# Attention for half of a pair's queries at a time, weight rows of 8 KB per partition in the last stage, three banks for the last block's sums, output rows by twos

**Trace summary.** The page is one execution under the profiler, slowest core; times in us unless marked ns, Lnnn a source line. Parts: engine busy times, 40 slices in busy tenths (PEclk is TensorE's granted clock), DMA queues, the critical chain, the costliest instruction groups (busy, mean ns, idle before and its releaser), DMA issues.

```text
span 1818.8 us, 32015 instructions
## 1 busy us (share of the span) xinstructions
PE 1765.1 (97%) x13337; PEld 1303.0 (72%) x13337; DVE 1021.6 (56%) x1291; ACT 781.7 (43%) x1163; POOL 427.1 (23%) x326
## 2 busy tenths in 40 slices
PE   7999999999999999999999999999999999999895
PEld 5777777777765778777777777777777777777364
DVE  6677777677754455555555555555555555555211
ACT  3444444444445545444444444444444444444101
POOL 3778777777770000000000000000000000000000
PEclk9999999999999999999999999999999999999967
DMA  9622131131006444444444443444444434545998
GB/s 270 158 63 56 41 79 41 40 79 41 20 9 215 145 150 155 135 151 137 141 139 140 139 150 128 151 135 144 139 140 139 144 135 139 184 164 191 368 387 304
DMA packets 178815, 258.59 MB, mean 142 GB/s; under 512 B 46704, under 2 KB 65136, under 8 KB 178032
## 3 DMA queue, kind: packets, MB, share of 16 engines
q1 hardware_dynamic: 178672, 256.54, 44.0%
HBM read 251.79 MB, written 9.96 MB: 144 GB/s over the span
## 4 chain that ended last, share of the span: by engine, by line
PE 60%; DMA 3%; ACT 2%; DVE 2%; SPq 2%; issue 1%; DVEq 0%
PE ring L1008 42%; PE ring L1018 6%; PE ring L1030 4%; PE pv L1065 3%; DMA wring<-in_moe_w_dram 2%; SPq L893 2%; DVE w_lo L1304 1%; ACT w_hi L1197 1%; PE ring L920 1%; PE ring L931 1%; DMA xraw<-in_moe_w_dram 1%; PE ring L1116 1%; PE ring L1065 0%; ACT hring L1204 0%; DMA out_dram<-wring 0%
## 5 line engine op out<-in xcount | busy, mean ns | idle before, releaser
L1008 PE MATMUL ring<-w_hi,x_split 128*128 128x512 f32 x2304 | 790.7, 404 | 3.3 <-DVE w_lo L1304 2.5
L1008 PEld LDWEIGHTS ring<-w_hi,x_split 128*128 128x128 f32 x2304 | 432.8, 188 | 116.6 <-issue 24.6
L1008 PE MATMUL ring<-w_lo,x_split 128*128 128x512 f32 x1152 | 449.9, 391 | 0.0
L1304 DVE TENSOR_TENSOR w_lo<-w_raw,w_hi 128x1024 fp32r<-128x1024 f32 x288 | 356.6, 1239 | 154.9 <-ACT w_hi L1197 154.9
L1242 ACT ACTIVATE wring<-ring,pw 128x512 f32<-128x512 f32 x218 | 149.9, 688 | 435.9 <-PE ring L1008 435.9
L1346 DVE COPY h_t<-ring 128x512 f32<-128x512 f32 x288 | 199.2, 692 | 237.0 <-PE ring L1018 236.8
L562 POOL TENSOR_TENSOR acc<-acc,pt 128x576 f32<-128x576 f32 x217 | 307.3, 1416 | 73.1 <-ACT pt L423 59.1
L1197 ACT ACTIVATE w_hi<-w_raw 128x1024 fp32r<-128x1024 f32 x288 | 302.2, 1049 | 0.0
L496 DVE TENSOR_REDUCE neg_part<-ring 116x2 f32<-116x768 f32 (+1 forms) x240 | 223.1, 947 | 99.4 <-PE ring L304 95.1
L423 ACT ACTIVATE pt<-ring 128x576 f32<-128x576 f32 x288 | 181.8, 650 | 225.0 <-PE ring L321 225.0
L1485 POOL TENSOR_TENSOR x_split<-xraw,x_split 128x512 fp32r<-128x512 f32 (+1 forms) x20 | 23.5, 1179 | 980.5 <-ACT x_split L1189 980.5
(11 more groups left out here) (218 smaller groups left out, 1771.7 us busy)
## 6 DMA issues: line engine op xcount, KB each, us to landing
w_raw<-in_moe_w_dram SPq DMA_DIRECT2D x288, 512.0 KB, 3.5
wring<-in_moe_w_dram SPq DMA_DIRECT2D x37, 1024.0 KB, 12.6
xraw<-in_moe_w_dram SPq DMA_DIRECT2D x10, 1024.0 KB, 14.6
q_raw<-in_q_dram SPq DMA_DIRECT2D x32, 288.0 KB, 5.6
v_raw<-in_v_dram SPq DMA_DIRECT2D x16, 576.0 KB, 4.3
k_raw<-in_k_dram SPq DMA_DIRECT2D x30, 288.0 KB, 7.2
hring<-in_moe_w_dram SPq DMA_DIRECT2D x6, 1024.0 KB, 14.5
spare<-in_moe_w_dram SPq DMA_DIRECT2D x5, 1024.0 KB, 16.5
```

The lines of the kernel that those rows point to most:

```text
L1008: last = pe.matmul(h_ps[n % 3][:, :], a[:, k, toks], w[:, k, :], start=(k == 0 and m == 0), stop=(k == DK - 1 and m == 2))
L1304: dve.tensor_tensor(w1_lo[v % 2][:, 2 * c:2 * c + 2, :], w1_raw[:, 2 * (p % RAWS):2 * (p % RAWS) + 2, :], w1_hi[v % 2][:, 2 * c:2 * c + 2, ...
```

**Starting point.**

| | before |
|---|---|
| three runs | 1818.91, 1819.76, 1820.73 us |
| profiled execution | 1820.6 us, of which the span from first to last instruction is 1818.8 us |
| mean granted TensorE clock | 0.982 |
| busy PE, DVE, ACT, POOL | 97%, 56%, 43%, 23% |
| HBM read | 251.79 MB |

**Reference program.**

```
q_pool = mean of each two neighbouring queries           # 4 x 8 heads, 576 queries, 1152 keys, D = 64
attn   = softmax(q_pool k^T / sqrt(64)) v                # 32 heads
x      = attn with the heads side by side                # 2304 tokens x 512
# first mixture: 8 experts, all used by all tokens
P      = exp(x @ w_gate - max); 8 rounds of dividing by row sums and by column sums
out    = sum over e of P[:, e] * (relu(x @ w1[e]) @ w2[e])      # w1 512x1024, w2 1024x512
# second mixture: 32 slots, 4 per expert
d      = softmax over tokens of out @ phi;   c = softmax over slots of out @ phi
slot_in  = d^T @ out
slot_out = relu(slot_in[e] @ s_w1[e]) @ s_w2[e]
result = c @ slot_out                                    # 2304 x 512
```

**Modification.**

**Attention.** The nine periods of a pair become two halves. In each half all of its items that go through the ring come first, natural tile and score step by turns (8 natural tiles in the first half, 7 in the second, 9 score steps in each), then `turn_max`, a `turn`, `add_keys` of the half before, and then all nine value steps. `pt` has 9 buffers in place of 8. DVE's, ACT's and GpSimd's programs follow the same order. `add_keys` of a half now comes one half later, and it waits for ACT to have kept the maxima that the `turn_max` ahead of it has put in the same bank.

```diff
-    PTS = 8
+    PTS = 9
-    PERIODS = STEPS // 2
+    NAT_HALF = [0, 8, NATS]
+    FIRST_HALF = 4
+    def row_phase(n):
+        made = [("nat", p, i) for p, i in nats_at(n)]
+        steps = [("s", n // 2, KT * (n % 2) + j) for j in range(KT)]
+        first = [steps.pop(0), ("turn", 1, 1)] if n == 0 else []
+        mixed = [x for pair in zip(made, steps) for x in pair]
+        both = min(len(made), len(steps))
+        return first + mixed + made[both:] + steps[both:]
 # TensorE
-            for p in range(PAIRS):
-                for r in range(PERIODS):
-                    for kind, a, n in row_phase(p, r):
-                        put(kind, a, n)
-                    if max_at(p, r):
-                        turn_max(*max_at(p, r))
-                    for s in products_at(p, r):
-                        times_v(p, s)
-                    if sum_at(p, r) is not None:
-                        add_keys(sum_at(p, r))
+            for n in range(LAST_HALF + 1):
+                for kind, a, i in row_phase(n):
+                    put(kind, a, i)
+                if n < LAST_HALF:
+                    turn_max((n + 1) // 2, (n + 1) % 2)
+                for _, a, i in turn_at(n):
+                    turn(a, i)
+                if n >= 1:
+                    add_keys(n - 1)
+                for j in range(KT):
+                    times_v(n // 2, KT * (n % 2) + j)
 # add_keys(n)
-                if n < LAST_HALF:
-                    pe.wait_ge(row_kept, n + 2)
+                if n < LAST_HALF - 1:
+                    pe.wait_ge(row_kept, n + 3)
```

**Last block.** Its sums go through three banks, and PE waits for DVE's add of the first ahead of the fourth alone:

```diff
             for q in range(QUADS):
-                product(NB - 1, q, h_ps[q % 2])
+                if q >= 3:
+                    pe.wait_ge(g_added, QUADS * (NB - 1) + q - 2)
+                product(NB - 1, q, h_ps[q % 3])
                 if q == 1:
                     turn_c(NB - 1)
-                if q + 2 < QUADS:
-                    pe.wait_ge(g_added, QUADS * (NB - 1) + q + 1)
```

```diff
+    w2_rows = w2.rearrange("e (u p j) d -> e u p j d", p=P, u=HALVES)
-    s_w1_u = s_w1.rearrange("e (k p) (n f) -> e n p k f", p=P, n=2)
-    s_w2_u = s_w2.rearrange("e (n j p) d -> e n p j d", p=P, n=2)
+    s_w1_rows = s_w1.rearrange("e (p n k) (u f) -> e n p k u f", p=P, n=2, u=HALVES)
+    s_w2_rows = s_w2.rearrange("e (n p j) d -> e n p j d", p=P, n=2)
+        def each_fourth(row, j):
+            return row.rearrange("p (n j) -> p j n", j=FB)[:, j, :]
+                if k == LOADS - 1:
+                    sp.dma_start(place[:, 0:FB // 2, :], rows[:, 0:FB // 2, :]).then_inc(arrived, 16)
+                    sp.dma_start(place[:, FB // 2:FB, :], rows[:, FB // 2:FB, :]).then_inc(last_in, 16)
 # first_product(e), n-th load
-                    if e > 0:
-                        pe.wait_ge(part_kept[n], e)
-                    for k in range(DK):
-                        last = pe.matmul(h_ps[n][k * SLOTS:(k + 1) * SLOTS, :], si_t[:, k, :], weights[:, k, :], start=True, stop=True)
+                    if e > 0 and n == 0:
+                        for u in range(2):
+                            pe.wait_ge(part_kept[u], e)
+                    for k in (2 * n, 2 * n + 1):
+                        for u in range(2):
+                            last = pe.matmul(h_ps[u][k * SLOTS:(k + 1) * SLOTS, :], si_t[:, k, :], weights[:, 2 * (k % 2) + u, :], start=True, stop=True)
 # turn_parts(e)
-                    last = pe.matmul(t_ps[e % 2][:, j * PER_E:(j + 1) * PER_E], part(e, j // 4)[:, j % 4 * P:(j % 4 + 1) * P],
+                    last = pe.matmul(t_ps[e % 2][:, j * PER_E:(j + 1) * PER_E], each_fourth(part(e, j // FB), j % FB),
```

```diff
-                sp.dma_start(out[AT_ONCE * r * P:AT_ONCE * (r + 1) * P, :].rearrange("(t p) d -> p t d", p=P), stage(r)).then_inc(o_out[r % STAGES], 16)
+                sp.dma_start(out[AT_ONCE * r * P:AT_ONCE * (r + 1) * P, :].rearrange("(p t) d -> p t d", p=P), stage(r)).then_inc(o_out[r % STAGES], 16)
```

More of the change, by code:

```diff
@@ L183, in attention @@
         added_last = sem("added_last")
-        LAST_HALF = 2 * PAIRS - 1
         def buffer(kind, p, n):
@@ L440, in _ @@
             keep_row(0, 0)
-            for p in range(PAIRS):
-                for r in range(PERIODS):
-                    for kind, a, n in row_phase(p, r):
-                        if kind == "s":
-                            exponentials(a, n)
-                            if n == KT:
-                                keep_o(2 * p)
-                        if kind == "turn":
-                            split(a, n)
-                    if max_at(p, r):
-                        keep_row(*max_at(p, r))
-                keep_o(2 * p + 1)
+            for n in range(LAST_HALF + 1):
+                for kind, a, i in row_phase(n):
+                    if kind == "s":
+                        exponentials(a, i)
+                    if kind == "turn":
+                        split(a, i)
+                if n < LAST_HALF:
+                    keep_row((n + 1) // 2, (n + 1) % 2)
+                for _, a, i in turn_at(n):
+                    split(a, i)
+                keep_o(n)
         @block.vector
@@ L527, in _ @@
                 read(kind, p, n)
-            for p in range(PAIRS):
-                for r in range(PERIODS):
-                    for kind, a, n in row_phase(p, r):
-                        read(kind, a, n)
-                    if sum_at(p, r) is not None:
-                        invert(sum_at(p, r))
-                    if p == PAIRS - 1:
-                        for j in range(max(1, 2 * r - KT), 2 * r + 2 - KT):
-                            add_last(j)
+            for n in range(LAST_HALF + 1):
+                for kind, a, i in row_phase(n):
+                    read(kind, a, i)
+                if n == LAST_HALF:
+                    for j in range(1, KT):
+                        add_last(j)
+                if n >= 1:
+                    invert(n - 1)
+                for _, a, i in turn_at(n):
+                    split(a, i)
             invert(LAST_HALF)
@@ L577, in _ @@
             pool_q(1)
-            for p in range(PAIRS):
-                for s in range(STEPS):
-                    if s % KT > 0 and 2 * p + s // KT < LAST_HALF:
-                        add(p, s)
-                    if s == 6 and p > 0:
-                        finish(2 * p - 1)
-                    if s == 4 and p + 2 < PAIRS:
+            for n in range(LAST_HALF + 1):
+                p, half = n // 2, n % 2
+                for j in range(1, KT):
+                    if n < LAST_HALF:
+                        add(p, KT * half + j)
+                    if half == 0 and j == 4 and p + 2 < PAIRS:
                         pool_q(p + 2)
-                    if s == 16:
-                        finish(2 * p)
+                if n >= 1:
+                    finish(n - 1)
 def tokens_of(n, m):
@@ L797, in split_place @@
             return t.bitcast(F32)
-        PLACES = [("x", rows_of_x(i), TT) for i in range(3)] \
+        PLACES = [("x", behind_c(i), TT) for i in range(3)] \
             + [("slots", four(i), last_user(i)) for i in EARLY_RING] \
@@ L1178, in _ @@
                         rows = slice(c * SLOTS, (c + 1) * SLOTS)
-                        last = pe.matmul(O_PS[r % 2][c][:, t * P:(t + 1) * P], c_t[rows, AT_ONCE * r + t, :], slot_out[rows, :], start=True, stop=True)
+                        last = pe.matmul(O_PS[r % 2][c][:, t * P:(t + 1) * P], c_pairs[rows, r, t, :], slot_out[rows, :], start=True, stop=True)
                 last.then_inc(o_made, 1)
```

78 lines of the change are left out of this document (35 added, 43 removed).

**Outcome.** New time over old: 0.9926, so faster.

| | before | after |
|---|---|---|
| median of four runs | 1819.37 us | 1805.8 us (1805.2 to 1807.11) |
| ratio, 95% interval | | 0.9926 (0.9913 to 0.9938) |
| span of the profiled execution | 1818.8 us | 1804.0 us |
| mean granted TensorE clock | 0.982 | 0.982 |
| busy PE, DVE, ACT, POOL | 97%, 56%, 43%, 23% | 97%, 55%, 43%, 24% |

The change gives 13.6 us where 18.6 were forecast. The total hides that the two halves of the forecast failed in opposite directions: attention gave more, the last stage next to nothing.

A forecast was written before the change was run, and what follows sets the result against it. PE was taken to bound attention and the transfers the last stage. Attention -9.5, long rows -7.7, load 47 in two transfers -0.9, output rows -0.5: -18.6 from 1820.6 gives 1802.0, as median 1801; 80% range 1785 to 1814.

The forecast's parts named there:

- The switches, 0.35 us each: Attention: each switch to value steps and back costs 0.35 us; nine per pair become two, 2.45 us saved per pair.
- The ring's stalls: Attention: PE waits for DVE's natural-tile reads; two natural-and-score pairs take 2.35 us, +1.8 us per pair.
- Rivals A and B: Attention: A, the ring takes the whole gain, 1811, 15 in 100; B, the ring doesn't bind, 1770, 10 in 100.
- A pair, 32.8 us: Attention: a middle pair takes 32.8 us instead of 33.33, 0.57 less; 13 of them give -7.4 us.
- Pair 14, +1.7; pair 15, -2.8; pair 0, -1: Attention's ends: pair 14 loses 1.7 us waiting for kept maxima, pair 15 gains 2.8, pair 0 gains 1.
- `columns` (D): Attention: rival, 5 in 100: DVE's `columns` meet GpSimd's work, 1.6 us more per pair, 22 us in all, 1823.
- Rows of 8 KB: Last stage: transfers go from 387 to 419 GB/s, a load takes 2.50 us instead of 2.72; 35 loads, -7.7 us.
- Rival C: Last stage: long rows give a third, 3.2 us in place of 7.7, total time 1806; 10 in 100.
- The copies (0.7) lie under the turn of the expert before; 0.: Last stage: both halves ready only with the second load; the 0.7 us copies hide under the previous expert's turn; 0.
- Stepped weight loads, 0: Last stage: weight loads reading steps of four elements cost nothing, hidden below the product before, or run in spare PE time.
- Rival E: Last stage: stepped loads double at lower clock, 0.2 us on each of 128, 26 us, 1821 or more; 4 in 100.
- PE's work for one expert is 3.8 us at the full clock and up to 7.4 at the half one, against 5.0.: Last stage: PE's product and turn per expert against 5.0 us for two loads; PE can fall behind, then catch up.

The follow-up runs named there:

- short_read: The changed kernel with VectorE reading only 192 of the 384 columns of each natural tile; 1775.99 us, ratio 0.9767.
- nat_one: The kernel `both` with each natural tile made from one product in place of three; 1768.37 us, ratio 0.9725.
- att_only: The new attention with everything behind it as in the kernel before; 1805.53 us, ratio 0.9928.
- both: The changed kernel with VectorE copying the next expert's product before the turn, and copies writing by fours so turns' weight loads have no step; 1795.01 us, ratio 0.9868.

**Why the prediction was right and where it failed.**

The time, 1805.8, lies in the range and the sign is right, but that it does is in part luck. The forecast of 1801 came out 5 us low through two errors of opposite sign: attention gave 5.2 us more than summed, and the last stage gave nothing where 9.1 were summed.

- *The switches, 0.35 us each.* The price is right: the rows of an added group read 0.35, and the two experiments that add groups pay 0.7 and 0.56 us per pair for two. What in them costs it, the number format or the rows, is not shown.
- *The ring's stalls.* Right: 2.38 us for two natural-and-score pairs against 2.35, free in the first step of a half, 30 us in all by `short_read`; of the 2.2 per middle pair 1.8 came back there. Rivals A and B, which doubled this term or dropped it, are out.
- *A pair, 32.8 us.* Measured 32.51, so 13 pairs gave 10.8 us in place of 7.4. Natural tiles and score steps took 20.1 us per pair, value steps, turns and sums 12.4. The terms give the same once each is put where the rows have it: 9.45 + 7.95 + 1.8 + 0.4 and 0.4 for the entry and exit of two value groups make 20.0, and 8.64 + 3.5 and the other 0.3 of the two switches make 12.4. What is left over is the wait of `add_keys`, put at 0.3: it is not in the trace of a middle pair. This term was mis-sized, and it is nearly all of the difference.
- *Pair 14, +1.7; pair 15, -2.8; pair 0, -1.* Measured +1.4, -3.2, -2.0. Attention: -14.7 in place of -9.5.
- *`columns` (D).* Three operations of 0.17 us in the new place; no block. Out, and the block of 1.35 us that the old order had on the last maxima is gone too. The margin is thin: in `nat_one` and `short_read`, where PE is faster, the first maxima meet GpSimd's product in every middle pair (0.7 us, rows at the end).
- *Rows of 8 KB.* The rate, 417 to 421 GB/s, and 2.49 us per load were right (the 28 loads in 76.25 us make 385 GB/s, not 387, which changes nothing), and -9.1 us for a PE that keeps up was near (10.5 between `att_only` and `both`). Rival C, a third of it, is out: with 3.2 us in place of 7.7 the last stage would have given 4.6 us. The Trainium skill's three cycles per packet ("DMA: Bandwidth & Descriptors", "Why small descriptors are slow (HBM only)") make an estimated 3.4%, the windows 8%.
- *"The copies (0.7) lie under the turn of the expert before; 0."* The step that failed. It was read from durations and not from VectorE's program, in which the copy stands behind the turn's. Before, the second half's bank was needed only by the second load's product, and that covered it; now both banks are written from the first load on. PE waited seven times, 6.9 us in all; six of the waits are VectorE's order. Undoing it gave 7.0 us.
- *Stepped weight loads, 0.* The other one. Rival E had the mechanism and the wrong level: it doubled the loads at the lower clock and asked 26 us; they double at the upper one. Taking the step off gave 10.2 us, not 26. Its place was right, the 4 in 100 too few. Its sign was in the profile: the mean of the turns' weight loads went from 0.27 to 0.33 us.
- *"PE's work for one expert is 3.8 us at the full clock and up to 7.4 at the half one, against 5.0."* This margin hung on the clock, which I took as a mix. With the wait and the step PE needs 8.46 us, and the granted clock was 0.66 (1702 to 1769) in place of 0.76 (1704 to 1767 before). The two windows after, 4 us each, at the start of the stage and a little later:

```profile
1708.00:1712.00 4.00, 3.93 (x25) 2.62 (x25) 0.00 (x0) 0.60 (x1) 0.00 (x0) 1.00 1.01 420
1720.00:1724.00 4.00, 3.03 (x15) 2.55 (x18) 0.79 (x2) 0.00 (x0) 0.00 (x0) 0.50 1.01 422
```

  With both edits the mean from 1702 to 1769 is 0.90. The low clock isn't the new stage's alone, though. In `att_only` the old last stage had 0.64, the transfers stayed full at 386 GB/s, and no time was lost:

```profile
1702.00:1769.00 67.00, 62.42 (x514) 39.38 (x506) 6.69 (x17) 5.46 (x9) 0.00 (x0) 0.64 1.05 386
```

  So a low clock by itself did not break the old stage's margin; the wait and the step broke the new one's, at such a clock. What moves the clock from one kernel to the next stays open: no run changes it alone.
- *Three banks 0, output rows -0.5.* Right: 1.4 us of waits gone and none of it at the end; 0.7 us less from the first output product on, which is too little to show in the median.

**What to carry to other kernels.**

Before a cost is put under other work, look in the copying engine's own program for what stands ahead of the copy; a duration that fits below another says nothing of its place. If a change lets the bounding resource go faster, work out the next one's pace at the lowest clock that the traces show, with the waits that the same change adds. When two repairs are each worth something alone, try them together before adding them up: here 7.0 and 10.2 made 10.8. A layout that makes a transfer cheap by giving a matrix engine strided weights was better paid for here in a copy that happens anyway.

**What the runs showed of the hardware.**

- A weight load of 128 x 128 float32 elements that lie 16 bytes apart, with its product of 4 columns, takes 0.236 us from start to start at both clock levels; neighbouring elements take 0.114 us at the upper and 0.216 at the lower. In the turn of the sums (128 columns moving in place of 4) the step shows as 0.02 us per load at most.
- Copies of ACT and DVE that read PSUM with a step of 16 bytes took 0.60 and 0.68 us, as plain ones.
- The 16 DMA engines moved 417 to 430 GB/s in rows of 8 KB and 386 to 387 in rows of 2 KB.
- When the third operation of `columns` starts while GpSimd is at work, it ends with GpSimd's operation, whatever its own length. In `nat_one` it took 0.73 us and ended 0.03 behind a GpSimd product of 0.81; before the change it took 1.35 beside an add of 1.42; alone it takes 0.17. It isn't delayed when GpSimd starts after it:

```profile
202.40 0.73 DVE L498 TENSOR_TENSOR neg_col<-neg_max,neg_col 128x6 fp32r<-128x6 f32 x1
```

```profile
202.29 0.81 POOL L558 TENSOR_TENSOR xraw<-o_sb,inv 128x288 f32<-128x288 f32 x1
```
